# Softmax sums of the first eight heads: on 64 rows of PSUM, inverted and spread on VectorE, in place of three transfers per pair

## What was changed

The first eight heads multiply with values padded by 64 columns of ones, so rows 64 to 127 of the result all hold the sums. VectorE transposes these rows in 32 x 32 squares out of PSUM (`turn_sums`), adds 1e-9 and inverts one column per square, transposes the inverses back over 32 columns (`spread`), and one multiplication normalises both heads of a pair, 128 x 576. For these heads the transfers `sum`, `inv_out` and `inv_in` are gone, and ScalarE's copy writes 64 rows. The bare periods' lists are reordered and lose a filler matmul; the order of parts in the products is changed, the last 64 rows of a pair's values come in one load instead of two, and the splits of the weights in periods 8 to 12 stand differently. Heads 8 to 31 keep the transfers.

```diff
-VALUES = {"A": (3, 0), "B": (4, 1), "C": (2,), "D": (5, 6)}
+VALUES = {"A": (4, 1), "B": (3, 0), "C": (2,), "D": (5, 6)}
...
-       "inv_in": 4, "norm0": 5, "norm1": 4, "norm_high": 4, "norm_low": 4, "split": -1, "load": -1, "load_v": 0, "split_v": 1}
-
-FIRST_LAST = H - 1
-LAG["inv_soon"] = 3
-LAG = {"full": LAG, "bare": dict(LAG, sum=3, norm0=6, norm1=5, norm_high=5, norm_low=5)}
+       "inv_in": 4, "norm0": 5, "norm1": 4, "norm_high": 4, "norm_low": 4, "split": -1, "load": -1, "load_v": 0, "split_v": 1,
+       "sums": 2, "inverse": 3, "spread": 3, "norm": 3, "high_soon": 3, "low_soon": 3}
+
+
+TURNED = H
+SOON = TURNED - 1
+SQUARE = 32
+LAG = {"full": LAG, "bare": LAG}
...
-    "bare": ["s1", "s0", "x1", "vA", "x2", "s4", "x3", "fill", "x4", "m", "vB", "vC", "vD"],
+    "bare": ["s1", "s0", "x1", "vA", "x2", "s4", "x3", "x4", "vB", "m", "vC", "vD"],
...
-    "bare": ["s1", "s0", "norm1", "s4", "inv", "norm0", "x1", "x2", "x3", "x4", "W1", "norm_low", "W2"],
+    "bare": ["s1", "s0", "s4", "inverse", "spread", "norm", "norm_low", "W1", "low_soon", "x1", "x2", "x3", "x4", "W2", "sums"],
...
-    "bare": ["W1", "x1", "x2", "x3", "m", "x4", "W2", "norm_high", "take"],
+    "bare": ["x1", "x2", "x3", "norm_high", "x4", "m", "W1", "W2", "take", "high_soon"],
...
-    "bare": ["load", "copy_k", "W1", "sum", "copy_q", "W2", "load_v", "inv_out", "m", "inv_soon", "inv_in"],
+    "bare": ["load", "copy_k", "W1", "copy_q", "W2", "load_v"],
...
-W_SPLIT = {8: (0,), 9: (1, 2), 10: (3, 4, 5), 11: (6, 7, 8, 9, 10), 12: (11, 12, 13, 14, 15, 16),
+W_SPLIT = {9: (0, 1, 2), 10: (3,), 11: (4, 5, 6, 7, 8, 9), 12: (10, 11, 12, 13, 14, 15, 16),
...
-        v_raw = sb("v_raw", [P, 2, NT, D + 1])
+        v_raw = sb("v_raw", [P, 2, NT, D])
...
-        v_pairs = [sb("v_even", [P, 2, NT, D + 1], at=v_at), v_raw]
...
+        v_pairs = [sb("v_odd", [P, 2, NT, 2 * D]), sb("v_even", [P, 2, NT, 2 * D], at=v_at)][::-1]
+        assert place[0] <= after
+        place[0] = x_at + 8 * KM * S + 4 * PT_COLS + 8 * NT * 2 * D
+        assert place[0] <= h_at
...
+        inv_t = inv_b[:, 0:S]
+        inv_squares = inv_t.rearrange("p (b i) -> p b i", i=SQUARE)
...
+        eps_t, inverse_t = sum_eps[:, 0:S // SQUARE], inv_sum[:, 0, 0:S // SQUARE]
...
-            return v_pairs[n // 2 % 2 if n < N_WHOLE else 1][:, n % 2, :, :]
+            return v_pair(n)[:, n % 2, :, :]
+
+        def v_pair(n):
+
+            return v_pairs[n // 2 % 2] if n < N_WHOLE else v_raw
...
-                    sp.dma_start(v_of(n + s)[0:S - 4 * P, 4, 0:D], v[b, h + s, 4 * P:S, :]).then_inc(loaded, 16)
+                sp.dma_start(v_pair(n)[0:S - 4 * P, :, 4, 0:D], v[b, h:h + 2, 4 * P:S, :].rearrange("s p d -> p s d")
+                             ).then_inc(loaded, 16)
...
-                elif name == "sum" and n % 2:
+                elif name == "sum" and n % 2 and n >= TURNED:
...
-                elif name == "inv_out" and n % 2:
+                elif name == "inv_out" and n % 2 and n >= TURNED:
...
-                elif (name == "inv_in" and n % 2 and n != FIRST_LAST) or (name == "inv_soon" and n == FIRST_LAST):
+                elif name == "inv_in" and n % 2 and n >= TURNED:
...
-                        last = mm(O_ps[0:D + 1, o:o + m], v_of(n)[:, j, :], whole[n % 2][:, PT_AT[i]:PT_AT[i] + m], start=first, stop=end)
+                        rows = P if n < TURNED else D + 1
+                        last = mm(O_ps[0:rows, o:o + m], v_of(n)[:, j, 0:rows], whole[n % 2][:, PT_AT[i]:PT_AT[i] + m], start=first, stop=end)
...
-                dve.wait_ge(sum_loaded[pair % 2], 16 * (pair // 2 + 1))
+                dve.wait_ge(sum_loaded[pair % 2], 16 * (pair // 2 + 1 - TURNED // 4))
...
-                dve.wait_ge(summed, pair + 1)
+                dve.wait_ge(summed, pair + 1 - TURNED // 2)
...
+
+            def turn_sums(n):
+                half = D * (n % 2)
+                if n >= 2:
+                    dve.wait_ge(x_normed, 2 * (n // 2))
+                dve.wait_ge(valued["D"], n + 1)
+                V.transpose(inv_t[half:half + D, :], O_ps[D:P, O_AT:O_AT + S]).then_inc(sums_turned, 1)
+
+            def inverse_turned(n):
+                pair = n // 2
+                dve.wait_ge(sums_turned, n + 1)
+                V.tensor_scalar(eps_t, inv_squares[:, :, 0], 1e-9, None, ALU.add).then_inc(summed_t, 1)
+                dve.wait_ge(summed_t, pair + 1)
+                V.reciprocal(inverse_t, eps_t).then_inc(inverted_t, 1)
+
+            def spread(n):
+                pair = n // 2
+                dve.wait_ge(inverted_t, pair + 1)
+                V.transpose(inv_squares, inverse_t.unsqueeze(2).broadcast_to([P, S // SQUARE, SQUARE])).then_inc(inv_spread, 1)
+
+            def normalise_pair(n):
+                pair = n // 2
+                dve.wait_ge(inv_spread, pair + 1)
+                dve.wait_ge(o_taken, n + 1)
+                if pair > 0:
+                    dve.wait_ge(x_lowed, pair)
+                V.tensor_tensor(x_f[:], o_f[:, pair % 2, :], inv_t, ALU.mult).then_inc(x_normed, 2)
...
-                elif name == "inv" and n % 2:
+                elif name == "inv" and n % 2 and n >= TURNED:
...
-                elif name == "norm%d" % (n % 2):
+                elif name == "norm%d" % (n % 2) and n >= TURNED:
...
-                elif name == "norm_low" and n % 2:
+                elif name == "sums" and n < TURNED:
+                    turn_sums(n)
+                elif name == "inverse" and n % 2 and n < TURNED:
+                    inverse_turned(n)
+                elif name == "spread" and n % 2 and n < TURNED:
+                    spread(n)
+                elif name == "norm" and n % 2 and n < TURNED:
+                    normalise_pair(n)
+                elif (name == "norm_low" and n % 2 and n != SOON) or (name == "low_soon" and n == SOON):
...
-                if n >= 4:
+                if n < TURNED:
+                    half, pair = D * (n % 2), n // 2
+                    if pair >= 2:
+                        act.wait_ge(x_normed, 2 * (pair - 1))
+                    A(o_f[half:half + D, pair % 2, :], O_ps[0:D, O_AT:O_AT + S], ACT.Copy).then_inc(o_taken, 1)
+                    return
+                if n < TURNED + 2:
+                    act.wait_ge(x_normed, TURNED - 2)
+                elif n < TURNED + 4:
+                    act.wait_ge(x_normed, TURNED)
+                else:
...
-                    act.wait_ge(sum_loaded[n // 2 % 2], 16 * (n // 4))
+                    act.wait_ge(sum_loaded[n // 2 % 2], 16 * (n // 4 - TURNED // 4))
...
-                elif name == "norm_high" and n % 2:
+                elif (name == "norm_high" and n % 2 and n != SOON) or (name == "high_soon" and n == SOON):
...
```

More of the change, by code:

```diff
@@ L56 @@
 STEPS = {"1": (0, 2), "2": (2, 4), "3": (4, 6), "4": (6, 7)}
+LONG_FIRST = ()
 T_BANK = {"1": 0, "2": 1, "3": 0, "4": 1}
@@ L177 @@
 FILL = 512
-ZEROED = 9
+ZEROED = 10
 def walk(step, names, weights=()):
@@ L354, in program @@
         summed, inverted = sem("summed"), sem("inverted")
+        sums_turned, summed_t, inverted_t, inv_spread = sem("sums_turned"), sem("summed_t"), sem("inverted_t"), sem("inv_spread")
         valued = {s: sem("valued_" + s) for s in VALUES}
@@ L481, in inv_out @@
                 pair = n // 2
-                sp.wait_ge(inverted, pair + 1)
+                sp.wait_ge(inverted, pair + 1 - TURNED // 2)
                 sp.dma_start(inv_d[pair, :].rearrange("(p c) -> p c", p=D), inv_sum[0:D, pair % 2, :]).then_inc(inv_stored, 16)
@@ L486, in inv_in @@
                 pair = n // 2
-                sp.wait_ge(inv_stored, 16 * (pair + 1))
-                if pair >= 1:
-                    sp.wait_ge(x_normed, 2 * pair)
+                sp.wait_ge(inv_stored, 16 * (pair + 1 - TURNED // 2))
+                sp.wait_ge(x_normed, 2 * pair)
                 sp.dma_start(inv_b[0:D, :], inv_d[pair:pair + 1, :].partition_broadcast(D)).then_inc(inv_loaded[pair % 2], 16)
@@ L652, in turned_scores @@
                         runs.append([j, q0, m])
-                at = 0
+                if s in LONG_FIRST:
+                    runs.reverse()
                 for j, q0, m in runs:
+                    at = min(PT_AT[i] for i in range(p0, p1) if PARTS[i][0] == j) - PT_AT[p0]
                     keys, o = slice(P * j, P * j + KEYS[j]), step_bank(n, s)[0:KEYS[j], at:at + m]
@@ L658, in turned_scores @@
                               start=False, stop=True)
-                    at += m
                 last.then_inc(turned[s], 1)
@@ L665, in values @@
                     if n < N_WHOLE:
-                        pe.wait_ge(v_loaded[n // 2 % 2], 64 * (n // 4 + 1))
+                        pe.wait_ge(v_loaded[n // 2 % 2], 48 * (n // 4 + 1))
                         if n == 0:
@@ L672, in values @@
                         pe.wait_ge(o_taken, n)
+                        pe.wait_ge(sums_turned, min(n, TURNED))
                 for i in VALUES[s]:
@@ L851, in normalise @@
```

(13 more changed lines are left out.)

## The program it belongs to

```python
q, k, v: (4, 8, 576, 64)
scores = where(i // 64 >= j // 64, q @ k.T / 8, -1e9)
attn = exp(scores - max(scores))
attn = attn / (sum(attn) + 1e-9)
x = (attn @ v) -> (2304, 512)
h = maximum(maximum(x @ w1, x @ w2), x @ w3); x = h @ w_out      # 512 -> 768 -> 512
h = x @ w_in; out = (h * cos(h)) @ w_out2                        # 512 -> 2048 -> 512
```

## Baseline

| | |
|---|---|
| time, median of three | 913.57 us (913.09 to 916.37) |
| the profiled execution | 910.18 us, span 908.4 us |
| PE busy | 888.8 us (98%) |
| VectorE busy (DVE) | 502.2 us (55%) |
| ScalarE busy (ACT) | 501.7 us (55%) |
| chain that ended last | PE 92%, DVE 3%, DMA 2%, ACT 1% |
| `inv_b<-inv_d` transfers | 16, 288 KB each, 3.7 us to landing |

### Its profile

One profiled execution on the slowest core, in us unless ns is written; L12 is line 12 of the kernel. 1 busy time (PEld: TensorE's weight loads), 2 busy tenths in 40 slices (PEclk: granted clock), 3 DMA queues, 4 the chain that ended last, 5 costly groups with the idle time before them and its releaser, 6 DMA issues.

```text
span 908.4 us, 15461 instructions
## 1 busy us (share of the span) xinstructions
PE 888.8 (98%) x5657; PEld 828.3 (91%) x5657; DVE 502.2 (55%) x1009; ACT 501.7 (55%) x997; POOL 204.3 (22%) x198
## 2 busy tenths in 40 slices
PE   8987999999999999999999999999999999999998
PEld 6765999999999999999999999999999899999997
DVE  4466874544545535431213688576576576576565
ACT  4555754554545445421332788566666566566665
POOL 8654552434333434210543000000000000000000
PEclk9999999999999999999999999999999999999999
DMA  5866423333233232102410600200200200200001
GB/s 128 209 167 169 138 61 80 73 79 81 54 84 75 67 93 55 54 25 78 137 61 15 233 1 1 70 1 1 69 0 0 69 0 0 69 0 0 35 1 36
DMA packets 53221, 58.31 MB, mean 64 GB/s; under 512 B 26161, under 2 KB 36890, under 8 KB 53162
## 3 DMA queue, kind: packets, MB, share of 16 engines
q1 hardware_dynamic: 52874, 57.32, 22.7%
q10 hardware_dynamic: 288, 0.20, 0.1%
HBM read 38.34 MB, written 9.51 MB: 53 GB/s over the span
## 4 chain that ended last, share of the span: by engine, by line
PE 92%; DVE 3%; DMA 2%; ACT 1%; issue 1%; SPq 1%; POOL 0%; POOLq 0%; DVEq 0%; ACTq 0%
PE M_ps L707 8%; PE M_ps L709 8%; PE M_ps L708 8%; PE S_ps L800 5%; PE S_ps L799 5%; PE S_ps L798 5%; PE O_ps L772 4%; PE O_ps L770 4%; PE O_ps L771 4%; PE M_ps L772 4%; PE M_ps L770 4%; PE M_ps L771 4%; PE M_ps L717 3%; PE M_ps L719 3%; PE M_ps L718 3%; PE S_ps L609 3%
## 5 line engine op out<-in xcount | busy, mean ns | idle before, releaser
L707 PE MATMUL M_ps<-x,w_h 128*128 128x288 f32 x576 | 171.2, 297 | 1.2 <-DVE x L862 1.2
L709 PE MATMUL M_ps<-x,w_h 128*128 128x288 f32 x576 | 169.6, 294 | 0.0
L708 PE MATMUL M_ps<-x,w_l 128*128 128x288 f32 x576 | 169.5, 294 | 0.0
L707 PEld LDWEIGHTS M_ps<-x,w_h 128*128 128x128 f32 x576 | 108.1, 188 | 3.0 <-DVE x L862 1.4
L834 DVE TENSOR_REDUCE neg_max<-S_ps 128x1 fp32r<-128x192 f32 (+4 forms) x160 | 71.1, 483 | 69.9 <-PE S_ps L609 69.8
L708 PEld LDWEIGHTS M_ps<-x,w_l 128*128 128x128 f32 x576 | 108.2, 188 | 0.1
L709 PEld LDWEIGHTS M_ps<-x,w_h 128*128 128x128 f32 x576 | 108.1, 188 | 0.0
L1138 ACT ACTIVATE away<-rest 128x384 f32<-128x384 f32 x96 | 50.5, 526 | 99.0 <-DVE rest L943 99.0
L1244 POOL TENSOR_TENSOR h_l<-h_f,h_h 128x288 fp32r<-128x288 f32 x48 | 39.7, 827 | 221.3 <-ACT h_h L1071 221.3
L873 DVE TENSOR_TENSOR m_tmp<-M_ps,m_tmp 128x288 f32<-128x288 f32 x48 | 21.9, 457 | 118.2 <-PE M_ps L709 118.1
L1053 ACT ACTIVATE pt_h<-T_ps 128x448 fp32r<-128x448 f32 (+1 forms) x88 | 44.2, 502 | 75.0 <-PE T_ps L657 74.5
(11 more groups left out here) (125 smaller groups left out, 2280.1 us busy)
## 6 DMA issues: line engine op xcount, KB each, us to landing
qk_hl<-qk_hm SPq DMA_DIRECT2D x64, 144.0 KB, 2.5
qk_raw<-qT SPq DMA_DIRECT2D x32, 144.0 KB, 3.1
qk_raw<-kT SPq DMA_DIRECT2D x32, 144.0 KB, 3.3
w_raw<-w SPq DMA_DIRECT2D x12, 384.0 KB, 4.7
inv_b<-inv_d SPq DMA_DIRECT2D x16, 288.0 KB, 3.7
y_d<-y_out SPq DMA_DIRECT2D x32, 144.0 KB, 1.8
y_raw<-y_d SPq DMA_DIRECT2D x6, 768.0 KB, 4.8
out<-o_out SPq DMA_DIRECT2D x17, 256.0 KB, 2.1
```

The lines of the kernel that those rows point to most:

```text
L707: mm(o, w_h, x_h, start=k == 0, stop=False)
L708: mm(o, w_l, x_h, start=False, stop=False)
L709: last = mm(o, w_h, x_l, start=False, stop=k == KM - 1)
```

## Expected

TensorE, busy 98% of the span, sets the time. Winning 8.3 us of idle and clock plus a little over 1 us of filler, less perhaps 1 us wider loads and 1 us stalls, nets about 7.5 us: 913.6 to 906, range 901.5 to 911.5.

## Timing with the edit

New time over old: 0.9908, so faster.

The kernel takes 905.53 us after the change (median of nine launches, 903.90 to 908.29) and 913.57 us before it (nine launches beside them, 910.57 to 916.37). The ratio is 0.9908, with a 95% interval of 0.9890 to 0.9927: 8.0 us, or 0.9%, faster. The forecast was 906 us, with faster by over 0.5% as the likely case.

The account below looks back on a forecast made before the run.

Parts of the forecast that it names:

- faster by over 0.5%: Whole kernel: the likely case, time falls by over 0.5%; chance 0.72, against 0.20 for within 0.5%.
- The mechanism that it named: Bare periods: VectorE stands behind the 6.31 us sums transfer; normalisation and ScalarE's copy follow, values wait 3.19 us.
- The waits that would go: TensorE's idle time from 42, 48 and 72 us: 1.2, 1.2 and 4.3 us, all taken as won.
- new stalls: Bare periods: transposed sums stand ahead of the next head's values on VectorE; a first 1 us or so remains.
- The clock: TensorE from 48 to 54 us: granted clock averages 0.74, costing about 1.6 us, taken as won.
- The filler matmul: TensorE's bare periods: the filler matmuls go, winning a little over 1 us by estimate.
- The wide values: TensorE's values matmuls: wider weight loads under them cost perhaps 1 us.
- VectorE's prices: Three VectorE transposes a pair at 0.76 us each: 2.3 us a pair, less the second normalisation.
- The way to a slower kernel that the forecast named: Bare periods: transposes double or GpSimd holds them up, maxima late, about 919 us; slower by over 0.5%: 0.08.

## Afterwards

### Why the prediction was right

The forecast was 906 us and the kernel took 905.53 us, against 913.57 us before (ratio 0.9908, 0.9890 to 0.9927). The mechanism that it named, VectorE held up by a transfer and the values on TensorE behind it, was the one. Two terms of its sum were off in opposite directions, so the closeness of the number is partly luck.

**The main cause.** What made the kernel faster is that VectorE no longer waits for transfers in the bare periods. Before, the sums of a pair went out through a transfer (1.8 to 6.3 us to landing in the profiled execution), and two more carried the inverses back. VectorE works in order: the normalisation of another head stood behind the wait for the sums, ScalarE's copy out of PSUM behind the normalisation, and the values on TensorE behind the copy, for 2.13 and 3.19 us. The timeline of before has the longer case, VectorE first and then ScalarE:

```profile
75.72 0.30 DVE L841 TENSOR_SCALAR sum_eps<-sums 64x18 f32<-64x18 f32 x1 [2.01 <-DMA sums<-o_f]
76.06 0.26 DVE L843 RECIPROCAL inv_sum<-sum_eps 64x18 f32<-64x18 f32 x1
76.24 1.83 DVE L855 TENSOR_TENSOR x_f<-o_f,inv_b 64x576 f32<-64x576 f32 x1
```

```profile
78.11 0.68 ACT L1066 ACTIVATE x<-x_f 128x576 fp32r<-128x576 f32 x1 [2.23 <-DVE x_f L855]
78.70 0.63 ACT L1061 ACTIVATE o_f<-O_ps 65x576 f32<-65x576 f32 x1
```

ScalarE's own wait is thus at its copy of the normalised pair, which stands directly ahead of the copy out of PSUM in its list. The change moves the two apart, and no run did that alone; but the copy out of PSUM goes into the very buffer that the normalisation at 76.24 us reads, so it could not have come before it.

After, VectorE does the whole work itself: two transpositions of the sums (0.78 us each) and 2.4 us for the rest of a pair, with no transfer. The first group of the next stage starts at 78.9 instead of 83.4 us. Three kernels show that it is this:
- with the change's side parts alone (no filler, new order of TensorE's and ScalarE's steps, moved splits, fewer loads), and the sums still going by transfers, the kernel took 914.02 us beside 914.44 us before, no gain;
- with the transfers issued all the same in the kernel after, but with no compute engine waiting for them, it took 907.10 us, so it was the wait, not the traffic, that cost most of the 8 us;
- with the waiting inversion moved behind the normalisation in the kernel before, it took 912.51 us beside 912.86 us, because VectorE then waited 6.2 us for the spread inverses and the maxima came late. This better place in the list does not replace the removal.

**The waits that would go: 6.7 us of idle time, less 1 us of new stalls, over-counted.** The forecast took all the idle time of three stretches, 1.2 + 1.2 + 4.3 us, as won, less about 1 us for stalls behind the new transposition. From 36 to 84 us TensorE idled 9.0 us in before's profile and 4.1 us in after's (the windows of 12 us: 1.82 + 2.04 + 0.79 + 4.31, and 0.28 + 0.51 + 2.18 + 1.14). So 4.9 us went where 5.7 were forecast, and 2.9 us of the waits that remain there are for the new transposition, not 1. The longest, 2.18 us, stood behind three splits of the weights. With the first four splits spread over four periods the kernel took 906.80 us, no faster: waits of 0.98, 1.46 and 0.98 us took its place. VectorE, busy for up to 5.0 of 6 us, seems to have become the tight engine of the bare periods; no run took work off it to test that.

**The clock: 1.6 us, under-counted by looking at one execution.** The forecast counted one stretch at a mean clock of 0.74. In the profiled pair that is not won at all: the clock falls once in either (0.74 from 48 us before, 0.72 from 66 us after, each behind waits of 2.1 and 2.2 us). But before's profiled execution, 910.18 us, was among its quickest; its median is 3.4 us above. The mean granted clock of a launch goes with this: its median is 0.994 over the 44 launches of before whose clock is on record (not the nine beside after) and 0.998 over the nine of after. Over a span of some 910 us the difference, 0.004, is 3.6 us of full-speed work, an estimate from these two numbers. The launches of before give a little less: the eight at 0.996 have a median of 912.48 us and the five at 0.990 one of 916.65, which is 0.7 us for 0.001, or 2.8 us for 0.004. The profiled pair differ by 3.5 us at mean clocks of 0.998 and 0.997; at an equal clock that would be about 4.4 us, and with the 3.6 us it makes 8.0 us, which is what the medians show. The clocks are given to 0.001, which is 0.9 us, so the split is good to about 1 us and the exact sum is luck.

Traces of slower launches show where such time goes. With the side parts alone (913.97 us, mean clock 0.992) the values waited 2.44 and 4.17 us for ScalarE's copy, the stretches of 6 us from 48 and 78 us were at 0.51 and 0.57, and the first group started at 86.7 us. With the filler removed alone (914.53 us, 0.993) they were at 0.61 and 0.67. So in both the clock fell twice in or right behind the bare periods, and in before's profile once. No slower launch of before itself was traced. Behind the first group the time was 825 to 826.4 us in the other kernels' traces too; only the one with the moved inversion had more, 828 us, with the clock at 0.75 in the 6 us from 84 us.

**The filler matmul: a little over 1 us forecast, nothing found.** Removed alone, it left the undisturbed bare periods at 5.77 us and the kernel at 913.59 beside 914.44 us (ratio 0.9988, 0.9972 to 1.0004). The interval would allow the 1 us; the length of the periods does not. It ran where TensorE would have waited for the maxima.

**The wide values, padded to 128 columns: 1 us forecast, up to 1.6 us found.** Alone they lengthen an undisturbed period by 0.20 us, and the kernel with them took 914.12 us beside 914.44 us. With the new order of TensorE's and ScalarE's steps alone a period is 5.56 us; with the whole change it is 5.87 us, against 5.77 us before. In the new order the width may thus cost up to 0.31 us a period. The two small terms nearly cancel, as forecast, but the pair is not filler against width; it is order against width.

**VectorE's prices held.** A transposition was taken at 0.76 us and takes 0.78 us, be it 64 or 128 rows. The Trainium skill's "VectorE: DVE Perf Modes", in "The three transpose paths", says that this transposition works on independent 32 x 32 blocks and not on a whole tile. The change relies on that; the rows here show only its price, and no run tried another size of block.

**The way to a slower kernel that the forecast named, transpositions held up by GpSimd, did not come.** In before a normalisation of 64 x 576 took 0.75 us alone and 1.83 us when it started at 76.24 us, 0.17 us behind a subtraction of GpSimd that lasted 1.39 us. "SBUF — State Buffer" of the Trainium skill, in "Who interferes with whom", has the rule: VectorE and GpSimd share one pair of ports as an exclusive lock, and whoever comes second is blocked for the whole instruction; an instruction of VectorE with two inputs in SBUF, as this one, falls under it against one of GpSimd that reads SBUF. By that rule VectorE would end 0.75 us after GpSimd's end at 77.46 us, at 78.21 us, an estimate from the trace's durations; it ended at 78.07 us, so the trace agrees to within 0.14 us. After, the eight transpositions out of PSUM (784 to 787 ns) and the four of the spread (778 to 779 ns) show no such length, though the one at 22.04 us and the three at 32.41, 44.47 and 56.80 us began while a subtraction of GpSimd ran. VectorE's own subtraction of the low part, with two inputs, still does: 1374 ns in the mean of four, against 0.76 us alone.

### What to carry to other kernels

A step that waits for a transfer in the list of an engine that works in order costs whatever stands behind it. Here moving the step moved the wait (912.51 beside 912.86 us), and doing the work on the engine itself took it off, for VectorE had the room. Price such waits from several executions, with the mean clock of each: the one that was profiled can be a quick one, and here the launches of one kernel differed in mean clock from 0.990 to 0.997. After the removal, look at the engine that took over the work, since the next waits are for it.

### What was not expected of the hardware

- The same transfer of the sums, 4.5 KB within SBUF, took 1.8 to 7.3 us to landing in the traces of the kernels that wait for it. Beside this, before's nine launches spread over 5.8 us (27 others over 7.6) and after's nine over 4.4 us. That the one causes the other fits the traces, but no run changed the landing time alone.
- Two of after's nine launches were at a mean clock of 1.000 and were the quickest (903.90 and 904.50 us); the slowest was at 0.994 (908.29 us).
- The length of a TensorE wait alone does not tell whether the clock falls. In after it is low behind a wait of 2.18 us (0.72) and not behind those of 0.23 to 0.46 and 1.14 us. In before a wait of 2.13 us was followed by 0.74, but one of 3.19 us, the longest, by 1.00, while with the side parts alone one of 4.17 us was followed by 0.57 and with the wide values alone one of 3.14 us by 0.72. That before's longest wait cost no clock fits its being a quick launch. What decides between these cases stays open.
